# The first expert's remaining rows held in the array while its weights stream past

## What was changed

The second part of the first expert takes 128 rows, no longer 192. Its rows are the held operand and 512 columns of the first matrix stream past; the result has rows on the partitions, passes ReLU there (`hrow`), is turned back by eight transposes, split (`hs_hi`, `hs_lo`), and used as the held operand of `down`. The next expert's rows are turned between these products. On VectorE, the table of the experts' order is made between early blocks, the row tables two blocks later, and the tables of output rows within the second part. The queue that loads rows issues the clearing of the second expert's unused rows before the first expert's second load. The second expert's first matrix comes in four blocks of 256 columns, in the order in which it is used, in place of four pieces of 128 rows; GpSimd issues the last four blocks' transfers after the first block's split. Overflow begins at 128 rows beyond the early part.

```diff
 HEAD, SHORT = 448, 352
-HEADS = (HEAD, HEAD, 432, 416, 400, 384, 368, SHORT)
-LONG = sum(rows > 3 * P for rows in HEADS)
+PART = 2 * P
+PART2 = P
+HEADS = (PART + PART2, HEAD, 432, 416, 400, 384, 368, SHORT)
+LONG = 1 + sum(rows > 3 * P for rows in HEADS[1:])
 OVER = 8
-PART = 2 * P
-PART2 = P + HALF
+SECOND = 4
...
 def units_before(p):
-    return KF * p + (KF if p else 0)
+    return KF * p + (SECOND if p else 0)
 
 
 def turns_before(p):
     return sum(len(row_tiles(HEADS[i])) for i in range(p))
+
+
+def loads_of(p, t):
+    return p + max(0, t - 1)
...
+        hs_hi = nc.alloc_sbuf_tensor_at("hs_hi", [P, HGROUPS, FT, P], F32R, offset=moe.rounded())
+        hrow = nc.alloc_sbuf_tensor_at("hrow", [P, F], F32, offset=moe.at + KF * P * 4)
...
-        def early_block(w, i):
+        def early_block(w, i, slot=0):
 
             kind, g = EARLY_BLOCKS[i]
             if kind == "down":
-                return piece(w, 0, KD + g)
-            return w[:, 0:W2AT].rearrange("p (k n) -> p k n", k=KD)[:, :, g * FT * P:(g + 1) * FT * P]
+                return piece(w, slot, KD + g)
+            return w[:, slot * SLOT:slot * SLOT + W2AT].rearrange("p (k n) -> p k n", k=KD)[:, :, g * FT * P:(g + 1) * FT * P]
+
+        def block_source(e, i):
+
+            kind, g = EARLY_BLOCKS[i]
+            if kind == "down":
+                return w_source(e, KD + g)
+            return w_pieces[bass.ds(e * PIECES, KD), :].rearrange("k (p n) -> p k n", p=P)[:, :, g * FT * P:(g + 1) * FT * P]
...
-            sp.wait_ge(scattered, 32 * NT)
             sp.wait_ge(half_ready, 2)
             second = sp.value_load(t_half[0:1, 0:1], min_val=0, max_val=PART)
-            load_part((0, 1), second, PART2)
-            sp.wait_ge(tables_ready, 1)
+            sp.wait_ge(tables_ready, 2)
             clear_head(1)
+            sp.wait_ge(scattered, 32 * NT)
+            load_part((3,), second, PART2)
...
-            pool.wait_ge(head.xb_in[1], 16)
-            load_weights(1, e, 1, w_source)
+            pool.wait_ge(head.xb_in[3], 32)
+
+            def load_block(i):
+                for w, landed in ((w_raw, raw_in[i]), (w_hi, hi_in[i])):
+                    dst = early_block(w, i, 1)
+                    if len(dst.shape) == 2:
+                        dst = dst.rearrange("p (k n) -> p k n", n=DM)
+                    pool.dma_start(dst, block_source(e, i)).then_inc(landed, 16)
+
+            def split_block(i):
+                pool.wait_ge(raw_in[i], 16)
+                pool.wait_ge(hi_in[i], 16)
+                pool.tensor_tensor(early_block(w_lo, i, 1), early_block(w_raw, i, 1), early_block(w_hi, i, 1).bitcast(F32),
+                                   ALU.subtract).then_inc(pieces_split, 1)
+
+            for i in range(KD):
+                load_block(i)
             pool.wait_ge(pieces_split, PIECES)
-            split_weights(1, 1)
+            split_block(0)
+            for i in range(KD, PIECES):
+                load_block(i)
+            for i in range(1, PIECES):
+                split_block(i)
             with pool.Fori(1, LONG // 2 + 1) as i:
                 for slot in range(2):
                     p = pool.snap(2 * i + slot)
                     e = pool.value_load(t_ord[0:1, bass.ds(p, 1)], min_val=0, max_val=E - 1)
-                    pool.wait_ge(head.y_done, 4 * (p - 1))
+                    pool.wait_ge(head.y_done, 4 * p - 5)
...
             def first_head():
-                for t, m in enumerate(row_tiles(PART2)):
-                    x_split(head, 2 + t, x_hi, t, m)
+                x_split(head, 2, x_hi, 0, PART2, 7)
                 for t in range(2):
                     y_copy(head, t, t, P)
-                for i in range(KF):
-                    up_split(head, KF + i, PART2, i)
+                for i in range(2):
+                    act.wait_ge(head.up_done, KF + 1 + i)
+                    act.activation(hrow[:, i * DM:(i + 1) * DM], ps[:, i, :], ACT.Relu).then_inc(head.hhi_ready, 1)
+                for i in range(2):
+                    act.wait_ge(head.up_done, KF + 3 + i)
+                    act.activation(hs_hi[:, 2 * i:2 * i + 2, :, :], ps[:, i, :].rearrange("p (g f n) -> p g f n", g=2, n=P),
+                                   ACT.Copy).then_inc(head.hhi_ready, 1)
                 turned_head(1)
...
+            def expert_order():
+                dve.wait_ge(counts_done, 1)
+                dve.memset(key[:, 0:1], float(16 * N))
...
+                dve.tensor_copy(t_ord[:, :], order).then_inc(tables_ready, 1)
+
+            def row_tables():
...
+            def y_tables():
...
+            expert_order()
+            up_early(5)
+            split_first(6)
+            row_tables()
+            up_early(6)
+            split_first(7)
+            up_early(7)
...
             def second_part():
-                for t, m in enumerate(row_tiles(PART2)):
-                    x_split(head, 2 + t, x_lo, x_hi, t, m)
-                for i in range(KF):
-                    up_split(head, KF + i, PART2, i)
+                x_split(head, 2, x_lo, x_hi, 0, PART2, 7)
+                y_tables()
+                for i in range(2):
+                    dve.wait_ge(head.hhi_ready, KF + 3 + i)
+                    half_hi = hs_hi[:, 2 * i:2 * i + 2, :, :]
+                    dve.tensor_tensor(hs_lo[:, 2 * i:2 * i + 2, :, :], ps[:, i, :].rearrange("p (g f n) -> p g f n", g=2, n=P),
+                                      half_hi.bitcast(F32), ALU.subtract).then_inc(head.hlo_ready, 2)
                 turned_head(1)
-                y_sum(0, PART2 % P)
...
             def do_head(p, slot, rows, next_rows, next_turns):
                 pe.wait_ge(head.xlo_ready, next_turns)
-                pe.wait_ge(pieces_split, PIECES * p + KD)
+                if p > 1:
+                    pe.wait_ge(pieces_split, PIECES * p + KD)
+
+                def w1_there(g):
+                    if p == 1:
+                        pe.wait_ge(pieces_split, PIECES + early_at("up", g))
 
                 def w2_there(g):
-                    pe.wait_ge(pieces_split, PIECES * p + (KD + g + 1))
+                    pe.wait_ge(pieces_split, PIECES * p + (early_at("down", g) if p == 1 else KD + g + 1))
 
...
             def second_part():
-                pe.wait_ge(head.xlo_ready, 4)
+                pe.wait_ge(head.xlo_ready, 3)
+                for i in range(2):
+                    for k in range(KD):
+                        cols = slice(k * F + i * DM, k * F + (i + 1) * DM)
+                        mm = three_passes(pe, ps[:, i, :], x_hi[:, k, 0:PART2], x_lo[:, k, 0:PART2], w_hi[:, cols], w_lo[:, cols],
+                                          k == 0, k == KD - 1)
+                    mm.then_inc(head.up_done, 1)
+
+                def turn_hidden(i):
+                    pe.wait_ge(head.hhi_ready, KF + 1 + i)
+                    for j in range(KD):
+                        at = (i * KD + j) * P
+                        mm = pe.transpose(ps[:, i, j * P:(j + 1) * P], hrow[:, at:at + P], ident[:, :])
+                    mm.then_inc(head.up_done, 1)
 
                 def turn_next(t):
-                    for t in (2 * t, 2 * t + 1):
-                        rows_there(head, 4, 2, t)
-                        turn_rows(t, row_tiles(HEAD)[t], head)
-
-                for g in range(HGROUPS):
-                    up(head, KF, 0, x_hi, x_lo, PART2, g)
-                    if g >= 1:
-                        down(head, KF, 0, PART2, g - 1, turn_next if g == HGROUPS - 1 else None, bank=4)
-                down(head, KF, 0, PART2, HGROUPS - 1, bank=4)
+                    rows_there(head, turns_before(1), loads_of(1, t), t)
+                    turn_rows(t, row_tiles(HEAD)[t], head)
+
+                def down_hidden(g):
+                    for f in range(FT):
+                        at = W2AT + (g * FT + f) * DM
+                        mm = three_passes(pe, ps[:, 4, :], hs_hi[:, g, f, :], hs_lo[:, g, f, :], w_hi[:, at:at + DM], w_lo[:, at:at + DM],
+                                          g == 0 and f == 0, g == HGROUPS - 1 and f == FT - 1)
+                    return mm
+
+                turn_hidden(0)
+                turn_hidden(1)
+                turn_next(0)
+                turn_next(1)
+                pe.wait_ge(head.hlo_ready, KF + 2)
+                down_hidden(0)
+                down_hidden(1)
+                turn_next(2)
+                pe.wait_ge(head.hlo_ready, KF + SECOND)
+                down_hidden(2)
+                turn_next(3)
+                down_hidden(3).then_inc(head.y_done, 1)
...
             up_early(3)
+            last_ranks()
             down_early(0, 1)
-            last_ranks()
...
-            turn_second(0)
-            turn_second(1)
+            turn_second()
```

(75 more changed lines are left out.)

## What the kernel has to compute

```python
N, D, E, F = (1536, 512, 8, 1024)
logits = x @ w_gate
noisy_logits = logits + np.log1p(np.exp(x @ w_noise)) * noise
top2 = np.argpartition(-noisy_logits, 2, axis=1)[:, :2]
...
for e in range(E):
    for k in range(2):
        mask = top2[:, k] == e
        h = np.maximum(x[mask] @ w1[e], 0.0)
        out[mask] += top2_w[mask, k, None] * (h @ w2[e])
```

## Where the time went without the edit

| what | before |
|---|---|
| time, median of 3 runs | 680.85 us (679.71 to 685.9) |
| profiled execution, its own time | 679.97 us |
| its span in the trace | 678.3 us |
| busy: PE / PEld / DVE / ACT / POOL | 661.9 / 557.1 / 270.6 / 210.1 / 308.7 us |
| chain that ended last: PE / DMA | 85% / 6% |
| HBM read / written | 104.23 / 25.41 MB |
| mean granted TensorE clock | 0.992 of full speed |

### Its profile

The page is one execution under the profiler, slowest core; times in us unless marked ns, Lnnn a source line. Parts: engine busy times, 40 slices in busy tenths (PEclk is TensorE's granted clock), DMA queues, the critical chain, the costliest instruction groups (busy, mean ns, idle before and its releaser), DMA issues.

```text
span 678.3 us, 10420 instructions
## 1 busy us (share of the span) xinstructions
PE 661.9 (98%) x4008; PEld 557.1 (82%) x4010; DVE 270.6 (40%) x624; ACT 210.1 (31%) x493; POOL 308.7 (46%) x278
## 2 busy tenths in 40 slices
PE   8999889999999999999999999999999999999998
PEld 4585778978898988889898888888888888888886
DVE  6677776241422316212212175663424235052230
ACT  3756963221311212111222224332224213251131
POOL 2536624768998585979899436002040020200000
PEclk9989979999999999999999999999999999999999
DMA  9997323899989593957988899802030020100001
GB/s 250 290 280 271 142 106 148 280 394 352 388 283 370 193 403 111 388 206 262 384 289 298 258 366 333 309 1 62 1 125 0 1 62 1 63 0 1 0 1 62
DMA packets 53128, 131.13 MB, mean 193 GB/s; under 512 B 6950, under 2 KB 8230, under 8 KB 53078
## 3 DMA queue, kind: packets, MB, share of 16 engines
q0 software_dynamic: 28080, 82.62, 34.6%
q1 hardware_dynamic: 24998, 47.83, 21.7%
HBM read 104.23 MB, written 25.41 MB: 191 GB/s over the span
## 4 chain that ended last, share of the span: by engine, by line
PE 85%; DMA 6%; DVE 2%; SPq 2%; POOL 1%; issue 1%; ACT 1%; POOLq 0%; ACTq 0%
PE ps L390 25%; PE ps L392 25%; PE ps L391 25%; DMA w_hi<-in_w_pieces_dram 3%; DMA wg<-in_w_gate_dram 3%; PE ps L1719 1%; PE ps L1653 1%; PE ps L1670 1%; SPq L353 1%; PE ps L1744 1%; PE ps L1578 1%; PE ps L1628 1%; PE ps L1745 1%; PE ps L1942 1%; DMA xb<-x_sorted 1%
## 5 line engine op out<-in xcount | busy, mean ns | idle before, releaser
L560 POOL TENSOR_TENSOR w_lo<-w_raw,w_hi 128x1024 fp32r<-128x1024 f32 x56 | 134.2, 2414 | 20.7 <-DMA w_hi<-in_w_pieces_dram 18.9
L390 PE MATMUL ps<-x_hi,w_hi 128*128 128x192 f32 (+7 forms) x256 | 85.8, 335 | 1.9 <-POOL w_lo L560 1.6
L753 ACT ACTIVATE h_hi<-ps 128x192 fp32r<-128x192 f32 (+7 forms) x64 | 31.0, 484 | 176.9 <-PE ps L392 176.9
L392 PE MATMUL ps<-x_hi,w_lo 128*128 128x192 f32 (+7 forms) x256 | 85.6, 334 | 0.0
L391 PE MATMUL ps<-x_lo,w_hi 128*128 128x192 f32 (+7 forms) x256 | 85.5, 334 | 0.0
L1500 DVE SCALAR_TENSOR_TENSOR sqr<-relu,sbb 128x512 f32<-128x512 f32 x48 | 36.2, 754 | 113.0 <-ACT relu L924 112.2
L391 PE MATMUL ps<-y_lo,w_hi 128*128 128x512 f32 (+1 forms) x200 | 76.1, 381 | 0.0
L390 PE MATMUL ps<-y_hi,w_hi 128*128 128x512 f32 (+1 forms) x200 | 76.1, 381 | 0.0
L392 PE MATMUL ps<-y_hi,w_lo 128*128 128x512 f32 (+1 forms) x200 | 76.1, 381 | 0.0
L390 PE MATMUL ps<-w_hi,g_hi 128*128 128x512 f32 x192 | 75.5, 393 | 0.0
L392 PE MATMUL ps<-w_hi,g_lo 128*128 128x512 f32 x192 | 74.8, 390 | 0.0
(11 more groups left out here) (242 smaller groups left out, 1186.6 us busy)
## 6 DMA issues: line engine op xcount, KB each, us to landing
w_raw<-in_w_pieces_dram POOLq DMA_DIRECT2D x56, 512.0 KB, 14.0
w_hi<-in_w_pieces_dram POOLq DMA_DIRECT2D x56, 512.0 KB, 15.0
x_sorted<-zrow SPq DMA_DIRECT2D x7, 896.0 KB, 13.9
xb<-x_sorted SPq DMA_DIRECT2D x22, 256.0 KB, 7.0
y_sorted<-ysb SPq DMA_DIRECT2D x22, 256.0 KB, 2.7
w_raw<-in_w_pieces_dram SPq DMA_DIRECT2D x8, 512.0 KB, 6.5
w_hi<-in_w_in_dram POOLq DMA_DIRECT2D x8, 512.0 KB, 7.8
w_raw<-in_w_in_dram SPq DMA_DIRECT2D x8, 512.0 KB, 9.2
```

Source lines behind the costliest of these rows:

```text
L390: pe.matmul(acc, l_hi, r_hi, start=start, stop=False, skip_group_check=True)
L392: return pe.matmul(acc, l_lo, r_hi, start=False, stop=stop, skip_group_check=True)
L560: pool.tensor_tensor(piece(w_lo, slot, k), piece(w_raw, slot, k), piece(w_hi, slot, k).bitcast(F32), ALU.subtract).then_inc(pieces_split, 1)
L753: act.activation(hi[:, i // FT % 2, i % FT, 0:rows], ps[:, i % FT, 0:rows], ACT.Relu).then_inc(sg.hhi_ready, 1)
```

## Measured

New time over old: 1.004, so close to no change.

The changed kernel takes 684.46 us (median of 20 runs, 680.9 to 687.11) against 680.84 us for the kernel before (20 runs, 678.06 to 685.9): a ratio of 1.004, 95% interval 1.0022 to 1.0059. It is a little slower. The profiled execution took 686.52 us, its span is 684.8 us, 6.5 us longer than the one before; the medians differ by 3.6 us, so the traces explain two executions that lie further apart than the kernels do.

What follows compares the result with a forecast made beforehand. TensorE was taken as the bound: 7.8 us freed, about 1 us new waiting, a 1.6 us gap closed and 1 us clearing start the second expert about 7.5 us earlier; 6.5 us survives: 680.85 - 6.5 = 674.4 us, range 670.0 to 682.5.

Steps and rivals of the forecast that it cites:

- The freed products: First expert's second part on TensorE: 19.8 us of products become 11.0 us plus eight transposes of about 1 us, freeing 7.8 us.
- 1 us of new waiting: New chain from products through ReLU, transposes and splits back to products: costs TensorE about 1 us of waiting.
- the closed gap: TensorE's 1.6 us wait before the second expert's first product should close, as that expert starts on one column block.
- Its rows now wait behind a clearing transfer, which I put at 1 us: Before the second expert's start: its rows wait behind a clearing transfer on the loading queue, put at 1 us.
- So what is removed from TensorE counts, as long as weights keep up: From the first expert's second part on, TensorE bounds the kernel, so time removed there counts if weights keep up.
- The third expert's weights as the next limit: Four third-expert splits are ready at 181.3, TensorE wants them at 187.4: the next limit, with 6.1 us in hand.
- an earlier first transfer: GpSimd's first weight transfer, at 121.78 before, should go out about 2 us earlier; narrower matrix pieces may give some back.
- The strongest other side: Over 128 late first-expert rows cause one overflow step, estimated 50 us, total about 725 us; slower by over 1%: chance 0.24.

## Afterwards

### Why the prediction was wrong

**The main cause of the outcome.** The change frees TensorE time as intended, and two side effects of it, neither of which was in the sum at its size, take the gain back. With both undone, the row loads put ahead of the clearing transfer and VectorE's gate operations placed where GpSimd splits nothing, the rest of the change takes 671.24 us, 0.9865 of the kernel before. As changed it takes 684.46 us, with only the gate operations moved 679.01 us, with only the loads put first 682.3 us. So the first repair alone gives back 5.4 us, the second alone 2.2 us, and both together 13.2 us, more than their sum: what each side effect costs depends on the other. (The gate operations are two groups of small VectorE operations beside the second expert's products.) The same move of the gate operations in the kernel before changes nothing (0.9999).

**The freed products: right.** The forecast was that 19.8 us of products give way to 11.0 us and eight transposes, and that the wait for the second expert's weights closes. From the turning of the second part's rows to the second expert's first product the kernel before took 145.80 - 118.49 = 27.3 us; with both side effects undone it took 136.17 - 117.93 = 18.2 us. That is 9.1 us less; the forecast of 7.8 us of products, less 1 us of new waiting, plus 1.6 us for the closed gap, makes 8.4 us. The wait at the new turn, where the hidden features are turned back, was 0.25 us, not 1 us.

**"Its rows now wait behind a clearing transfer, which I put at 1 us": mis-sized.** The second part's rows are loaded behind the clearing of the second expert's unused rows; the 1 us came from no row of a trace. The load took 5.78 us behind the 896 KB of clearing. TensorE idled 3.68 us for it (0.60 us before), and at half its clock the twelve products behind took 5.1 us in place of 2.9, 2.2 us more. GpSimd's first weight transfer waits for the same rows: it went out at 123.69, not 2 us earlier than 121.78 but 1.9 us later. With the load ahead of the clearing and the gate operations moved it went out at 118.03. The error was to price the transfer by a guess and to follow it to one reader. The third expert's weights come behind it too: with the gate operations alone moved TensorE waited 4.4 us for their splits, with the load put first as well 0.91 us.

**"So what is removed from TensorE counts, as long as weights keep up": the step that was missing.** The sum had only TensorE and weights in it. VectorE's few small operations at the start of the second expert, 0.15 to 0.36 us each in the kernel before, ran there by chance of timing between two of GpSimd's splits. In the changed kernel GpSimd issues the last four blocks' transfers after the first split, so that the next blocks have landed when it gets to them, and four splits run one behind the other. A subtraction of eight columns then took 7.03 us and ended 0.03 us after the run of splits. The split of the second expert's hidden features stands behind these operations on VectorE and started only at 154.52, so TensorE idled 7.16 us, and some ten products behind it started 0.37 us apart in place of 0.20.

In the two traces this adds up. From the moment when TensorE is free for the second part's rows, the wait for them is 3.1 us longer, the way from their turning to the second expert's first product 7.2 us shorter (20.1 us against 27.3), and from there to the third expert's first product 9.2 us longer (50.9 us against 41.7): 3.1 - 7.2 + 9.2 = 5.1 us, and 5.0 us measured to the end (565.4 us against 560.4). The other 1.5 us between the spans lie ahead of that moment, which came at 119.40 us against 117.89; in the six profiled kernels that have the change it came between 116.50 and 122.42 us, so this part is not shown to be the change's. Counted from that moment the profiled executions took 559.5 us with only the gate operations moved, 560.4 us with only the loads put first and 551.5 us with both.

The Trainium skill bears on this in the page "SBUF — State Buffer", section "Who interferes with whom": a VectorE instruction with two SBUF inputs contends with a GpSimd instruction that reads SBUF, copies and operations with a scalar can contend too, where their operands allow a mode with two ports, and the loser is fully blocked. The traces agree: a subtraction of two SBUF operands (7.03 us), an operation with a scalar (14.12 us) and a copy (2.25 us) were all held while GpSimd was splitting, and the splits of `x` and `h` with one operand in PSUM were not (0.42 and 0.55 us). The page has the block last for the other's whole instruction; here it went on over several of them, 7.03 us against 2.36 us from one split to the next, and the measurement decides.

**Why the hold was hard to remove.** When only the first group was moved, the kernel took 687.53 us, and the second group was held 14.12 us behind the third expert's eight splits. When only the rows were loaded first, it took 682.3 us, with a hold of 14.48 us at the same place. With both of these edits it took 680.3 us, with a hold of 9.34 us there. In the runs made, TensorE's wait on VectorE went only when both groups were moved.

**The third expert's weights as the next limit: right in kind.** The forecast gave these weights 6.1 us in hand, plus 2 us from an earlier first transfer. With both side effects undone TensorE still waited 0.91 us for their splits.

**The strongest other side was not what happened.** It was an overflow step for first-expert rows beyond 128, at some 50 us. None ran: TensorE has 84 instructions fewer, all accounted for by the change.

### What to carry to other kernels

Before freeing time on the bounding engine, look for the small operations of the engines beside it: a VectorE operation that reads only SBUF, however short, can wait for a whole run of GpSimd's tensor operations, so give it a place where GpSimd computes nothing. (Operations with an operand in PSUM were not held here; giving the held ones such an operand was not tried.) On a queue that serves several needs, put the transfer that an engine waits for ahead of the large one that nobody waits for yet, and look who else starts on its arrival. When one hold is removed, look in the trace for the next operation of the same kind before judging the theory by the time.

### What was not expected of the hardware

- VectorE can be held across several GpSimd instructions when these run without a gap: 7.03 us, 14.12 us and 14.48 us, each ended within 0.1 us of the run's end. It is not always the end: the hold of 2.00 us in the changed kernel ended with the first of four splits, and the one of 9.34 us, with the first group and the load moved, with the fifth of seven. In the kernel before, with splits 2.5 us apart for 2.39 us of work, it got in after one (holds of 1.51 and 2.25 us). Why the same eight splits follow each other with a gap of 0.1 us there and without one here, and what lets VectorE in within a run, the traces don't show.
- The granted clock fell to about half after a wait of 3.68 us in the changed kernel (0.53 from 123 to 129 us). In the run with both groups of gate operations moved it stayed at 1.00 from 118 to 146 us after a wait of 3.70 us at the same place. That execution had been at 1.00 from 60 to 118 us, the changed kernel's at 0.89 from 60 to 100 us and 0.96 from 100 to 118. Whether this made the difference is not known.
